# A fused attention, dense layer and mixture of experts on one core: two queues at the begin, and hidden tiles that run on across chunk seams

## The chip, the cores and the metric

The kernel runs on one core of one Trainium2 chip. The metric is the device time of one execution in microseconds; for the kernel before it is the median of three executions. The profile is one further execution with its own time.

## The reference, cut to what matters

```python
# attention, 2 batches x 8 heads, 768 rows, 64 dims, 6 bits per bucket
q_bucket = sum(((q @ proj) > 0) * 2**arange(6))      # k_bucket likewise
scores = where(q_bucket[:, None] == k_bucket[None, :], q @ k.T / 8, -1e9)
attn = exp(scores - scores.max(-1))
x = (attn / (attn.sum(-1) + 1e-9)) @ v               # heads side by side: 1536 x 512
# dense layer
h = x @ w_in                                         # 1536 x 2048
x = (h * sigmoid(h)) @ w_out                         # 1536 x 512
# mixture: rows with x @ w_skip > 0 go to the expert of their largest gate logit
out = x;  out[rows] = x[rows] + gate * (relu(x[rows] @ w1[e]) @ w2[e])
```

## The kernel before, in words

Each engine (TensorE = PE, VectorE = DVE, ScalarE = ACT, GpSimd = POOL, SyncE = SP) has its program written out by hand, and semaphores tie them together; no scheduler orders anything. Products keep nearly float32 precision by splitting each operand into a rounded high part (ACT casts it) and the low remainder (DVE or POOL subtracts), and by three matmuls: high by high, low by high, high by low.

**Attention** takes 16 heads as 8 pairs. Preparing a pair (`prep`, line 597) has four kinds of items: T transposes q or k on PE, and ACT (`split_high`) and DVE split it into `hi_rows` and `lo_rows`; J projects onto the bucket directions and DVE writes bucket rows of +-1 into `q_mask` and `k_mask`; M multiplies masks and features (line 630), 12 matmuls of 384 columns for a head, and DVE takes the maximum of each; MT transposes the row maxima (line 634), whose negative is the shift row. The operands of the scores are put together by transfers: SP copies features into the mask tiles (`spread_features`), bucket rows (`spread_query_masks`, `spread_key_masks`), high and low parts (`spread_parts`) and the shift row (`lay_shift`, line 387). For pair 0 the items up to the first head's MT run ahead of everything; those of later pairs are woven into the pair before. A pair then has 12 steps: four score matmuls (lines 648 and 651), two exponentials on ACT (`probs_hi`, line 935, and `probs`, line 937), the low part on POOL (line 1447; in the last pair on DVE, line 1161), and two steps later (`LAG = 2`) six value matmuls (line 669), which add to `value_ps`. Row sums are read off `value_ps` by ACT (`read_sums`), gathered by SP, inverted by DVE (`invert`), spread by SP, and DVE normalises (`normalise`, line 1183) during the next pair; ACT and POOL split the result into `xt_hi` and `xt_lo`.

**The dense layer** runs over three chunks of 512 tokens with 16 f tiles of 128 hidden features each. `hidden` (line 725) is 12 matmuls of 512 columns into one of two banks; ACT takes the sigmoid (line 996), DVE multiplies (`gf`, line 1237), ACT casts `g_hi` (line 999), DVE subtracts `g_lo` (line 1241), and `project` (line 736) is 12 matmuls into four accumulators. PE runs product n + 2 between the projects, so two hidden tiles are ahead, but within one chunk only: at a seam all of a chunk's projects come first, then the next chunk's first two products, and PE's next project waits for their `g`. The accumulators are copied into `y` behind the chunk's last project, half by ACT and half by DVE, and dot products with the gate rows (`spread_gate_row`, `gate_dot`) go along with the next chunk. Weights come from SP's loads, `wi_lo` and `wo_lo` from POOL (lines 1476 and 1480).

**The mixture** counts and routes rows, and runs 8 experts; behind them SP reads how many extra blocks are needed (`n_extra`, line 584) and branches (line 585). SP's begin and end read, with `load_qk` at line 343:

```python
sp.dma_start(proj2[0:D, :], proj).then_inc(proj_in, 16)   # line 438
sp.dma_start(proj2[D:P, :], proj).then_inc(proj_in, 16)
sp.dma_start(cst[:], const).then_inc(const_in, 16)
load_qk(0, first_in)
load_v(0)
spread_features(0, 0)
...
for b in range(XB):
    sp.wait_ge(res_out[b], 16 * (E // XB))
sp.wait_ge(plan_ready, 1)
count = sp.value_load(n_extra[0:1, 0:1], min_val=0, max_val=XTRA)
```

## Time and profile before

| | |
|---|---|
| median of 3 executions | 673.49 us (671.62 to 673.57) |
| the profiled execution, and the span in its profile | 673.61 us, 671.7 us |
| mean granted TensorE clock | 0.971 of full |
| PE busy, weight loads (PEld) | 629.1 us (94%), 555.6 us (83%) |
| DVE, ACT, POOL busy | 386.9 (58%), 370.0 (55%), 373.7 us (56%) |
| chain that ended last, by engine | PE 82%, DMA 6%, DVE 4% |
| transfers | 111.21 MB, mean 166 GB/s |

An engine's busy time counts its instructions alone, waits not. The chain that ended last is followed back from the last instruction through whatever released each step, so it says where time was spent that nothing hid. Sums in what follows are made against the profiled execution. In the trace's rows "SPq" is SP issuing a transfer, "PEld" a weight load, and a bracket at a row's end gives the idle time of that engine just before it, and what ended it.

### The profile page before, as it was taken

The page shows a single profiled execution, that of the slowest core. Times are in us where ns is not written, and L with a number is a line of the kernel's source. Part 1 is how long each engine was busy: PE and PEld are TensorE (multiplying, and loading weights), DVE is VectorE, ACT ScalarE, POOL GpSimd, SP SyncE. Part 2 cuts the span into 40 slices and gives each one's busy share as a digit, 9 for nine tenths or more (in the row PEclk, how much of TensorE's full clock was granted, in tenths as well). Part 3 has the DMA queues.
Part 4 walks back from the last instruction along what each step waited for, and adds up shares of the span by engine and source line. Part 5 has one row for each costly group of instructions (what it writes and reads, how often), then busy time and mean ns, then how long its engine had stood idle before and what let it go on. Part 6 is the DMA issues. An engine that isn't in the chain of part 4 may idle for free.

```text
span 671.7 us, 10907 instructions
## 1 busy us (share of the span) xinstructions
PE 629.1 (94%) x3324; PEld 555.6 (83%) x3324; DVE 386.9 (58%) x722; ACT 370.0 (55%) x571; POOL 373.7 (56%) x259
## 2 busy tenths in 40 slices
PE   4799999999999999999999999999999937999996
PEld 3688999999999988778887888877888737999995
DVE  6567777686767776343335774338773443454452
ACT  2266777777777778544445654456555431543540
POOL 3257888898989863465554555546555460322221
PEclk9599999999999999999999999999999967999999
DMA  6847787786969752344353545454354649799610
GB/s 145 175 98 170 163 196 156 170 188 140 223 135 206 157 136 56 102 125 125 111 162 119 158 128 164 138 194 135 132 176 136 218 173 317 274 371 339 243 44 25
DMA packets 97995, 111.21 MB, mean 166 GB/s; under 512 B 36883, under 2 KB 63731, under 8 KB 97968
## 3 DMA queue, kind: packets, MB, share of 16 engines
q1 hardware_dynamic: 96368, 107.78, 58.5%
q0 software_dynamic: 1600, 3.10, 1.2%
q8 instruction: 13, 0.21, 0.1%
q14 instruction: 14, 0.11, 0.1%
HBM read 76.24 MB, written 13.45 MB: 134 GB/s over the span
## 4 chain that ended last, share of the span: by engine, by line
PE 82%; DMA 6%; DVE 4%; issue 2%; ACT 2%; SPq 2%; POOL 1%; POOLq 0%; ACTq 0%; DVEq 0%
PE bank L732 17%; PE value_ps L669 12%; PE bank L853 9%; PE bank L865 7%; PE bank L741 6%; PE bank L743 6%; PE bank L742 6%; PE work_ps L630 5%; PE score_ps L648 5%; PE score_ps L651 4%; PE work_ps L618 2%; DMA q_lm<-shift_rows 1%; DVE half_max L1147 1%; DMA k_mask<-hi_rows 1%; DMA raw_k<-in_k 1%
## 5 line engine op out<-in xcount | busy, mean ns | idle before, releaser
L1447 POOL TENSOR_TENSOR probs_lo<-probs,probs_hi 128x772 fp32r<-128x772 f32 x84 | 159.6, 1902 | 49.3 <-ACT probs L937 49.0
L1480 POOL TENSOR_TENSOR wo_lo<-raw_rows,wo_hi 128x512 fp32r<-128x512 f32 x48 | 62.7, 1306 | 116.7 <-ACT wo_hi L992 116.7
L935 ACT ACTIVATE probs_hi<-score_ps 128x768 fp32r<-128x768 f32 x96 | 78.5, 817 | 63.5 <-PE score_ps L651 62.7
L1147 DVE TENSOR_REDUCE half_max<-work_ps 128x1 f32<-128x384 f32 x184 | 98.6, 554 | 25.5 <-PE work_ps L630 19.7
L1237 DVE TENSOR_TENSOR gf<-bank,sig 128x512 f32<-128x512 f32 x48 | 33.2, 691 | 96.6 <-ACT sig L996 96.6
L1476 POOL TENSOR_TENSOR wi_lo<-raw_rows,wi_hi 128x512 fp32r<-128x512 f32 x48 | 76.0, 1583 | 16.9 <-ACT wi_hi L958 13.2
L996 ACT ACTIVATE sig<-bank 128x512 f32<-128x512 f32 x48 | 28.7, 598 | 102.7 <-PE bank L732 102.6
L937 ACT ACTIVATE probs<-score_ps 128x768 f32<-128x768 f32 x96 | 77.8, 810 | 0.0
L741 PE MATMUL bank<-wo_hi,g_hi 128*128 128x512 f32 x188 | 73.7, 392 | 3.1 <-DVE g_lo L1241 2.5
L743 PE MATMUL bank<-wo_hi,g_lo 128*128 128x512 f32 x188 | 73.2, 389 | 0.0
L742 PE MATMUL bank<-wo_lo,g_hi 128*128 128x512 f32 x188 | 73.1, 389 | 0.0
L630 PE MATMUL work_ps<-k_mask,q_mask 76*128 76x384 f32 x184 | 66.9, 367 | 2.4 <-DMA k_mask<-k_mask 1.1
L669 PE MATMUL value_ps<-probs_hi,v_hi 128*128 128x386 f32 x192 | 67.2, 350 | 2.0 <-DVE un L1169 0.8
L669 PE MATMUL value_ps<-probs_lo,v_hi 128*128 128x386 f32 x192 | 66.7, 347 | 0.0
L669 PE MATMUL value_ps<-probs_hi,v_lo 128*128 128x386 f32 x192 | 65.6, 342 | 0.0
L1241 DVE TENSOR_TENSOR g_lo<-gf,g_hi 128x512 fp32r<-128x512 f32 x48 | 49.2, 1024 | 22.2 <-ACT g_hi L999 20.6
L651 PE MATMUL score_ps<-q_lm,k_mask 77*128 77x384 f32 x192 | 55.7, 349 | 0.0
L648 PE MATMUL score_ps<-q_hh,k_hl 128*128 128x384 f32 x192 | 52.3, 349 | 1.6 <-DMA q_lm<-shift_rows 1.2
L732 PE MATMUL bank<-xt_hi,wi_hi 128*128 128x512 f32 x192 | 51.5, 390 | 0.6 <-POOL wi_lo L1476 0.6
L732 PE MATMUL bank<-xt_lo,wi_hi 128*128 128x512 f32 x192 | 51.3, 389 | 0.0
L732 PE MATMUL bank<-xt_hi,wi_lo 128*128 128x512 f32 x192 | 51.3, 389 | 0.0
L1347 DVE TENSOR_TENSOR w_lo<-w_raw,w_hi 128x1024 fp32r<-128x1024 f32 x24 | 35.8, 1520 | 24.9 <-ACT w_hi L1060 20.8
(167 smaller groups left out, 1263.4 us busy)
## 6 DMA issues: line engine op xcount, KB each, us to landing
w_raw<-in_moe_w SPq DMA_DIRECT2D x8, 2048.0 KB, 9.8
raw_rows<-in_moe_w_in SPq DMA_DIRECT2D x48, 256.0 KB, 3.0
raw_rows<-in_moe_w_out SPq DMA_DIRECT2D x48, 256.0 KB, 2.6
w_raw<-in_moe_w SPq DMA_DIRECT2D x16, 512.0 KB, 3.7
w_more<-in_moe_w SPq DMA_DIRECT2D x4, 2048.0 KB, 10.7
q_hh<-hi_rows SPq DMA_DIRECT2D x32, 192.0 KB, 3.5
expert_rows<-pad_rows SPq DMA_DIRECT2D x19, 257.0 KB, 4.4
raw_q<-in_q SPq DMA_DIRECT2D x16, 192.0 KB, 4.1
```

Source lines behind the costliest of these rows:

```text
L630: last = pe.matmul(bank[:, 0:HALF], q_mask[a][0:SHIFT_ROW, x * P:(x + 1) * P], k_mask[u][a][0:SHIFT_ROW, cols], start=True, stop=True)
L648: pe.matmul(o[h], k_hl[u][a][:, keys], q_hh[u][a][:, cols[h]], start=True, stop=False)
L651: last = pe.matmul(o[h], k_mask[u][a][0:SHIFT_ROW + 1, keys], q_lm[u][a][0:SHIFT_ROW + 1, cols[h]], start=False, stop=True)
L669: last = pe.matmul(value_ps[:, h, 0:HALF + 2], w[u][:, s, :], e[:, h, :], start=(j == 0 and k_ == 0), stop=(j == KT - 1 and k_ == 2))
L732: last = pe.matmul(h_ps[s][:], w[:, s, d, :], x[:, d, tok], start=(k_ == 0), stop=(k_ == 3 * DT - 1))
L741: pe.matmul(acc_ps[t][:], g_hi[:, s, rows], wo_hi[:, s, :], start=f_is_first, stop=False)
L742: pe.matmul(acc_ps[t][:], g_hi[:, s, rows], wo_lo[:, s, :], start=False, stop=False)
L743: last = pe.matmul(acc_ps[t][:], g_lo[:, s, rows], wo_hi[:, s, :], start=False, stop=f_is_last)
L935: act.activation(probs_hi[s % RING][:, :, 0:HALF], score_ps[s % 2][:, :, 0:HALF], ACT.Exp, scale=float(D) ** -0.5)
L937: act.activation(probs[s % 2][:, :, 0:HALF], score_ps[s % 2][:, :, 0:HALF], ACT.Exp, scale=float(D) ** -0.5).then_inc(exp_done, 1)
L1147: dve.tensor_reduce(half_max[a][:, x, h:h + 1], ps, AX.X, ALU.max).then_inc(work_free, 1)
L1447: pool.tensor_tensor(probs_lo[s % RING][:], probs[s % 2][:], probs_hi[s % RING][:].bitcast(F32), ALU.subtract).then_inc(probs_ready, 1)
```

## The change

- **Begin.** SP's first transfers are q, k and v of pair 0; the constants and the projection go out on ACT's queue. Behind each of ACT's first four casts stands a copy of the first head's features into `q_mask` or `k_mask`, and the first mask product waits for these (`own_features`) and not for transfers. ACT's queue also issues the second head's feature copies, all mask copies and the second head's parts of pair 0.
- **Added matmuls.** `stay_busy` multiplies a tile of zeros (`spare`, bfloat16, 128 x 128) into a bank of `value_ps` that the first value products overwrite: 36 at PE's start, 24 ahead of the first mask product, 5 ahead of each of seven later items, 24 ahead of pair 0.
- **Last pair.** The first hidden product stands ahead of the last step's values; `normalise` and `split_x` of the pair before come two steps earlier; the last sums and values are read within f tile 0; DVE makes the first two `wo_hi`, and POOL both `wo_lo` ahead of the next `wi_lo`. SP loads weight tiles 2 and 3 (and 4) earlier.
- **Seams.** For chunks 1 and 2 the first product stands ahead of the chunk before's last project, and the second behind it; the copies into `y` move into the first f tile of the next chunk, and gate rows and dot products shift by one tile.
- **Count.** The load of `n_extra` moves ahead of the waits for the outputs.

```diff
 # SP
-            sp.dma_start(proj2[0:D, :], proj).then_inc(proj_in, 16)
-            sp.dma_start(proj2[D:P, :], proj).then_inc(proj_in, 16)
-            sp.dma_start(cst[:], const).then_inc(const_in, 16)
             load_qk(0, first_in)
             load_v(0)
-            spread_features(0, 0)
             spread_parts(0, 0, 0)
-            spread_query_masks(0, 0)
-            spread_key_masks(0, 0)
             lay_shift(0, 0, 0)
-            spread_parts(0, 0, 1)
...
             load_wi(2, 2, 0)
+            load_wi(3, 3, 1)
+            load_wo(2, 2, 0)
+            load_wo(3, 3, 1)
             gather_sums(PAIRS - 1)
...
+            sp.wait_ge(plan_ready, 1)
+            count = sp.value_load(n_extra[0:1, 0:1], min_val=0, max_val=XTRA)
             for b in range(XB):
                 sp.wait_ge(res_out[b], 16 * (E // XB))
-            sp.wait_ge(plan_ready, 1)
-            count = sp.value_load(n_extra[0:1, 0:1], min_val=0, max_val=XTRA)
 # PE
+            def stay_busy(count):
+                for _ in range(count):
+                    pe.matmul(value_ps[:, 0, 0:P], spare[:], spare[:], start=True, stop=True)
+            pe.wait_ge(spare_ready, 1)
+            stay_busy(36)
             pe.wait_ge(const_in, 16)
             for idx in range(AHEAD):
                 if idx == FIRST_AT[_J[0]]:
                     pe.wait_ge(proj_ready, 1)
+                if idx == FIRST_AT[_M[0]]:
+                    stay_busy(24)
+                if idx >= FIRST_AT[_M[6]]:
+                    stay_busy(5)
                 prep(0, 0, idx)
+            stay_busy(24)
...
-            for s in range(STEPS - LAG, STEPS):
-                for _ in values(PAIRS - 1, 1, s):
-                    pass
+            for _ in values(PAIRS - 1, 1, STEPS - 2):
+                pass
+            pe.wait_ge(work_free, NI * PAIRS)
+            pe.wait_ge(x_ready, 2 * PAIRS)
+            hidden(0, 0, 0)
+            for _ in values(PAIRS - 1, 1, STEPS - 1):
+                pass
             for c in range(NCH):
-                pe.wait_ge(x_ready, 2 * PAIRS + (2 if (c + 1) * CH > S else 0))
                 n = FT * c
-                hidden(n, c, 0)
+                if c:
+                    pe.wait_ge(x_ready, 2 * PAIRS + 2)
+                    hidden(n, c, 0)
+                    project(n - 1, False, True, 1)
                 hidden(n + 1, c, 1)
...
-                if not last:
-                    project(FT * c + FT - 1, False, True, 1)
 # ACT
+            act.dma_start(cst[:], const).then_inc(const_in, 16)
+            act.dma_start(proj2[0:D, :], proj).then_inc(proj_in, 16)
+            act.dma_start(proj2[D:P, :], proj).then_inc(proj_in, 16)
             for idx in range(NTI):
                 split_high(0, idx)
+                _, _, x, h = item_of(0, idx)
+                own = q_mask[0] if x == "q" else k_mask[0][0]
+                act.wait_ge(hi_ready, idx + 1)
+                cols = slice(h * HALF, (h + 1) * HALF)
+                act.copy(own[0:D, cols], hi_rows[0:D, "qk".index(x), cols].bitcast(F32)).then_inc(own_features, 1)
+            features_to(act, 0, 1)
+            act.wait_ge(work_free, at(0, "J", 0, "q", 1) + 1)
+            query_masks_to(act, 0)
+            act.wait_ge(work_free, at(0, "J", 0, "k", 1) + 1)
+            key_masks_to(act, 0)
             split_values(0, 0)
+            parts_to(act, 0, 1)
             pair(0, 0, None, first=True)
 # DVE, and ACT's half alike with t in range(0, TT, 2)
                     for j in range(DOT_TILES):
-                        f_tile(FT * c + j, j % 2, (E + 1) * (c - 1) + j if j <= E else None)
+                        f_tile(FT * c + j, j % 2, (E + 1) * (c - 1) + j - 1 if j else None)
+                        if j == 0:
+                            dve.wait_ge(out_done, FT * c + 2)
+                            for t in range(1, TT, 2):
+                                dve.tensor_copy(y[:, TT * (c - 1) + t, 0:DM], acc_ps[t][:]).then_inc(y_dve, 1)
```

At the program's begin, SP's queue issued these before (each row one transfer or several alike; `raw_q` and `raw_k` are pair 0's q and k, `proj` and `cst` the constants):

```order
L438 DMA proj<-in_proj 64x6
L439 DMA proj<-in_proj 64x6
L440 DMA cst<-in_const 128x366
L343 DMA raw_q<-in_q 128x6x64 x2
L343 DMA raw_k<-in_k 128x6x64 x2
L346 DMA raw_v<-in_v 128x2x384
L350 DMA q_mask<-hi_rows 64x768
L350 DMA k_mask<-hi_rows 64x768
```

and issues these now,

```order
L371 DMA raw_q<-in_q 128x6x64 x2
L371 DMA raw_k<-in_k 128x6x64 x2
L374 DMA raw_v<-in_v 128x2x384
L339 DMA q_hh<-hi_rows 64x768 x2
L339 DMA k_hl<-hi_rows 64x768
L339 DMA q_lm<-lo_rows 64x768
L339 DMA k_hl<-lo_rows 64x768
L401 DMA q_lm<-shift_rows 1x6x128
```

while ACT's queue now begins with the following (before it held no transfer and only the four casts of line 923):

```order
L1007 DMA cst<-in_const 128x366
L1008 DMA proj<-in_proj 64x6
L1009 DMA proj<-in_proj 64x6
L951 ACT_TABLE_LOAD
L951 CAST hi_rows<-work_ps 128x384
L1016 CAST q_mask<-hi_rows 64x384
...
L339 DMA q_mask<-hi_rows 64x768
L339 DMA k_mask<-hi_rows 64x768
L356 DMA q_lm<-q_mask 12x768 x2
L356 DMA q_mask<-q_mask 12x768
L360 DMA k_mask<-k_mask 13x768
L958 CAST v_hi<-raw_v 128x6x64 x2
```

The three small loads and the copies of features and masks went from SP to ACT, the first head's features became ACT copies, and SP's parts (`q_hh`, `k_hl`, `q_lm`) follow straight behind v.

On PE, from the last projection of pair 0 to its first score matmul, before:

```order
L623 MATMUL work_ps<-hi_rows,proj_lo 128x384
L624 MATMUL work_ps<-lo_rows,proj_hi 128x384
L630 MATMUL score_ps<-k_mask,q_mask 128x384 x4
L630 MATMUL work_ps<-k_mask,q_mask 128x384 x2
L630 MATMUL score_ps<-k_mask,q_mask 128x384 x4
L630 MATMUL work_ps<-k_mask,q_mask 128x384 x2
L634 MATMUL score_ps<-cst,row_max 6x128
L630 MATMUL work_ps<-k_mask,q_mask 128x384 x3
```

and now:

```order
L636 MATMUL work_ps<-lo_rows,proj_hi 128x384
L727 MATMUL value_ps<-spare 128x128 x24
L645 MATMUL score_ps<-k_mask,q_mask 128x384 x4
L645 MATMUL work_ps<-k_mask,q_mask 128x384 x2
L727 MATMUL value_ps<-spare 128x128 x5
L645 MATMUL score_ps<-k_mask,q_mask 128x384
L727 MATMUL value_ps<-spare 128x128 x5
...
L727 MATMUL value_ps<-spare 128x128 x5
L649 MATMUL score_ps<-cst,row_max 6x128
L727 MATMUL value_ps<-spare 128x128 x24
L645 MATMUL work_ps<-k_mask,q_mask 128x384 x3
```

The matmuls of `spare` stand ahead of, between and behind the mask products; the cut rows repeat the pair of five and one.

On PE at a chunk's end, before, project 15 and then the products of tiles 16 and 17 and project 16:

```order
L741 MATMUL bank<-wo_hi,g_hi 128x512
L742 MATMUL bank<-wo_lo,g_hi 128x512
L743 MATMUL bank<-wo_hi,g_lo 128x512
L732 MATMUL bank<-xt_hi,wi_hi 128x512 x4
L732 MATMUL bank<-xt_lo,wi_hi 128x512 x4
L732 MATMUL bank<-xt_hi,wi_lo 128x512 x4
L732 MATMUL bank<-xt_hi,wi_hi 128x512 x4
L732 MATMUL bank<-xt_lo,wi_hi 128x512 x4
L732 MATMUL bank<-xt_hi,wi_lo 128x512 x4
L741 MATMUL bank<-wo_hi,g_hi 128x512
```

and now, from the product of tile 16 through project 15 to the product of tile 17 and project 16:

```order
L754 MATMUL bank<-xt_hi,wi_hi 128x512 x4
L754 MATMUL bank<-xt_lo,wi_hi 128x512 x4
L754 MATMUL bank<-xt_hi,wi_lo 128x512 x4
L763 MATMUL bank<-wo_hi,g_hi 128x512
...
L763 MATMUL bank<-wo_hi,g_hi 128x512
L764 MATMUL bank<-wo_lo,g_hi 128x512
L765 MATMUL bank<-wo_hi,g_lo 128x512
L754 MATMUL bank<-xt_hi,wi_hi 128x512 x4
...
L754 MATMUL bank<-xt_hi,wi_lo 128x512 x4
L763 MATMUL bank<-wo_hi,g_hi 128x512
```

Project 15 now stands between the two products of the next chunk, where both products stood behind it.

## Rows read from the trace of the kernel before

**Rows 1.** The page: granted TensorE clock in tenths, 40 equal slices.
```profile
PEclk9599999999999999999999999999999967999999
```

**Rows 2.** Chain of waits, 0 to 66 us: start us, us, what.
```profile
3.27 3.93 DMA raw_q<-in_q
...
15.36 5.07 DVE half_max L1147 x11
...
57.94 3.30 DMA q_lm<-shift_rows
```

**Rows 3.** Timeline, 0 to 25 us: start, us, instruction [idle before].
```profile
0.72 0.60 SPq L438 DMA_DIRECT2D proj<-in_proj  x1
...
2.62 1.29 SPq L343 DMA_DIRECT2D raw_q<-in_q  x2
...
7.24 0.42 DVE L1121 TENSOR_TENSOR proj_lo<-proj_f,proj_hi 128x256 fp32r<-128x256 f32 x1
...
7.34 1.51 PE L618 MATMUL work_ps<-cst,raw_q 128*128 128x128 f32 x6 [7.34 <-DMA raw_q<-in_q]
...
8.24 0.48 ACT L923 CAST hi_rows<-work_ps 128x384 fp32r<-128x384 f32 x1 [6.24 <-PE work_ps L618]
...
12.75 1.30 DVE L1144 TENSOR_SCALAR k_mask<-work_ps,cst 45x384 fp32r<-45x384 f32 x2
...
14.91 0.94 PE L630 MATMUL score_ps<-k_mask,q_mask 76*128 76x384 f32 x4 [2.05 <-DMA k_mask<-hi_rows]
...
22.09 0.70 SPq L387 DMA_DIRECT2D q_lm<-shift_rows  x1
...
24.66 0.84 PE L648 MATMUL score_ps<-q_hh,k_hl 128*128 128x384 f32 x2
```

**Rows 4.** By stretch: busy of five engines, granted clock, DMA share, GB/s.
```profile
14.90:17.90 3.00, 2.90 (x11) 1.80 (x11) 2.54 (x6) 0.00 (x0) 0.00 (x0) 1.00 1.02 222
...
24.60:34.70 10.10, 10.09 (x32) 9.58 (x32) 4.92 (x9) 4.54 (x6) 5.51 (x3) 0.50 0.99 203
```

**Rows 5.** Chain of waits, window 262 to 300 us.
```profile
291.11 2.72 PE bank L732 x12
```

**Rows 6.** Timeline, 524 to 575 us, PE.
```profile
545.09 0.51 PE L772 MATMUL bank<-routed,ones_bf 128*128 128x32 bf16 x12
```

**Rows 7.** The page's costliest groups of instructions: busy, mean ns | idle before.
```profile
L1447 POOL TENSOR_TENSOR probs_lo<-probs,probs_hi 128x772 fp32r<-128x772 f32 x84 | 159.6, 1902 | 49.3 <-ACT probs L937 49.0
...
L935 ACT ACTIVATE probs_hi<-score_ps 128x768 fp32r<-128x768 f32 x96 | 78.5, 817 | 63.5 <-PE score_ps L651 62.7
```

**Rows 8.** Timeline, 262 to 292 us, of PE, SP, DVE and POOL.
```profile
268.13 0.44 PE L669 MATMUL value_ps<-probs_hi,v_hi 128*128 128x386 f32 x1 [0.82 <-DVE probs_lo L1161]
...
270.37 1.15 SPq L393 DMA_DIRECT2D sums<-den  x2
...
275.44 0.47 PE L741 MATMUL bank<-wo_hi,g_hi 128*128 128x512 f32 x1 [0.49 <-DVE g_lo L1241]
...
281.34 1.15 DVE L1183 SCALAR_TENSOR_TENSOR xf<-un,rden 128x384 f32<-128x384 f32 x2 [3.08 <-DMA rden<-inverse_rows]
...
284.36 1.99 POOL L1455 TENSOR_TENSOR xt_lo<-xf,xt_hi 128x384 fp32r<-128x384 f32 x2
...
288.09 0.50 PE L741 MATMUL bank<-wo_hi,g_hi 128*128 128x512 f32 x1 [0.62 <-POOL wo_lo L1480]
```

**Rows 9.** Timeline, 352 to 378 us, PE at the first seam of two chunks.
```profile
364.24 1.07 PE L732 MATMUL bank<-xt_hi,wi_lo 128*128 128x512 f32 x4
...
365.81 0.47 PE L741 MATMUL bank<-wo_hi,g_hi 128*128 128x512 f32 x1 [0.50 <-DVE g_lo L1241]
...
366.12 0.39 PE L742 MATMUL bank<-wo_lo,g_hi 128*128 128x512 f32 x1
```

**Rows 10.** Lines 584 and 585: ns min/median/max, first and last start us.
```profile
L584 SPq TENSOR_LOAD <-n_extra x1: 497/497/497, 670.4 to 670.4; - x1
...
L585 SPq COMPARE_BRANCH  x1: 50/50/50, 671.3 to 671.3; - x1
```

More of the change, by code:

```diff
@@ L787, in _ @@
                     pe.wait_ge(y_dve, 2 * c)
-                    project(n, True, False, 0)
+                project(n, True, False, 0)
                 def tiles(n):
@@ L1018, in spread_gate_row, with f_tile, turned_back @@
                 act.copy(row_ps[k % 2][:], gate_rows[k % (E + 1)]).then_inc(gate_row_ready, 1)
+            def f_tile(n, turn, s, more, gate_row=None, begin=False):
+                act.wait_ge(h_full, n + 3)
+                act.activation(sig[:, s, :], h_ps[s][:], ACT.Sigmoid).then_inc(sig_ready, 1)
+                if begin and s == 0:
+                    read_sums(PAIRS - 1, 1, 1)
+                if not begin:
+                    split_wo(n, turn, s)
+                act.wait_ge(h_free, n + 3)
+                act.copy(g_hi[:, s, :], gf[:, s, :]).then_inc(g_hi_ready, 1)
+                if gate_row is not None:
+                    spread_gate_row(gate_row)
+                if more:
+                    split_wi(n + 2, turn + 1, s)
+            for s in (0, 1):
+                f_tile(s, 0, s, True, begin=True)
+            for h in (0, 1):
+                split_x(PAIRS // 2 - 1, PAIRS - 1, 1, h)
+            def turned_back(t):
+                act.wait_ge(turn_full, t + 1)
+                act.copy(yt[:, t, :], last_turn_ps[t][:]).then_inc(turn_free, 1)
             def exponentials_of(g):
@@ L1040, in _ @@
                     act.activation(table[:], cst[:, 0:1], ACT.Exp)
-                    break
-                act.wait_ge(out_done, FT * (c + 1) + 2)
-                for t in range(0, TT, 2):
-                    act.copy(y[:, TT * c + t, 0:DM], acc_ps[t][:]).then_inc(y_act, 1)
-                spread_gate_row((E + 1) * c)
             for t in range(0, TT, 2):
@@ L1201, in pair, with split_wo @@
                         low_exponentials(p, s)
-                    if s in (STEPS - 3, STEPS - 2) and not first:
-                        normalise(p - 1, 1 - u, s - STEPS + 3)
+                    of_x = s - (STEPS - 5 if last else STEPS - 3)
+                    if of_x in (0, 1) and not first:
+                        normalise(p - 1, 1 - u, of_x)
+                    if s in (STEPS - 3, STEPS - 2) and last:
+                        split_wo(s - STEPS + 3)
                     if s == LAG + 1 and not first:
                         invert(p - 1)
+            def split_wo(s):
+                dve.wait_ge(raw_out_in[s], 16)
+                dve.tensor_copy(wo_hi[:, s, :], raw_out[:, s, :]).then_inc(wo_hi_ready, 1)
             dve.wait_ge(const_in, 16)
@@ L1325, in _ @@
                         f_tile(FT * NCH - 2 + s, s)
-                    break
-                dve.wait_ge(out_done, FT * (c + 1) + 2)
-                for t in range(1, TT, 2):
-                    dve.tensor_copy(y[:, TT * c + t, 0:DM], acc_ps[t][:]).then_inc(y_dve, 1)
                 if c == 0:
@@ L1488, in _ @@
                 low_wo(s, s)
+            for s in (0, 1):
                 low_wi(s + 2, s)
```

91 lines of the change are left out of this document (48 added, 43 removed).

## The prediction

> **What bounds the kernel.** I read the clock line of the page first, then the chain of waits, then the timeline around each place that the diff touches. The clock line [rows 1] is full except in the second slice and around slice 33; the change reaches only the former. PE works nearly without a break in between, so what can be won is its idle time and its half-speed time.
>
> The begin is a chain [rows 2, 3]: SP issues three small loads from 0.72 on, q only at 2.62; the second half of q lands 3.93 us after its issue at 3.27, and PE transposes at 7.34. DVE writes the last bucket rows of `k_mask` at 12.75 to 14.05, but PE's first mask matmul starts at 14.91: it waited 2.05 us, at the end for the k features that SP copies. DVE then takes the row maxima at 5.07/11 = 0.46 us each, the shift row goes out at 22.09, the first score runs at 24.66. The granted clock was full to 17.9, though DVE's pace left PE a matmul only every 0.46 us; from there it was half [rows 1, 4], and rose only after some 10 us of matmuls end to end: 32 in 10.1 us, 0.316 each. Full clock gives 2.72/12 = 0.227 us for 512 columns [rows 5], so 0.170 for these 384.
>
> **A, the first score.** Without the three loads ahead of it q lands 2.62 - 0.72 = 1.9 us earlier, at 5.3, and k likewise. DVE's projection chain (done at 7.24 + 0.42 = 7.66 [rows 3]) starts later by at most one issue, 0.6 us, since its loads are now ACT's second and third: low parts can start at 7.7 to 8.3, where before they waited for the first cast's end at 8.24 + 0.48 = 8.7. ACT makes an own copy behind each cast, eight operations at 0.48 us from an estimated 6.2 on, so the last cast ends near 9.7 and, a cast's length later, the last low part near 10.3. Four bucket-row operations at 1.30/2 = 0.65 follow: 12.9, against 14.05. The mask matmul starts there, for `own_features` is long counted: 14.91 - 12.9, 2.0 us earlier. Maxima, transpose and shift row keep their durations, so the shift row goes out near 20.1. Before, it was in flight for 24.66 - 22.09 = 2.6 us at most, with few transfers beside it; now ACT's five loads of the second head's parts run beside it, and a shift row beside busy transfers took 3.30 [rows 2]. The first score comes at 22.7 to 23.4: A is 1.3 to 2.0, I take 1.6.
>
> The transfer engines were full at 14.9 to 17.9 (share 1.02 [rows 4]). The Trainium skill, "DMA: Bandwidth & Descriptors", section "Issuing engines are not separate DMA queues", speaks against a second queue: transfers of all issuers interleave on the same 16 engines, and only issue time is saved. The row with share 1.02 agrees; by that rule alone A would sit at its lower end and the sum at 663.5. A stays between the ends because four feature copies shrink to two.
>
> The moved issues: ACT issues 14 DMAs ahead of its first exponential (three loads, two feature copies, four mask copies, five part copies), at some 0.7 us each like SP's [rows 3]; the last goes out near 20. `v_hi` moves behind the mask copies, to about 16, and its first reader is a value matmul near 27 (23 and the 4.2 under B). SP's loads for the next pair move up with the shift row. All of it costs nothing as long as the first score comes after 20; if ACT were later than that, each further issue would delay the first exponential by 0.7.
>
> **B, the clock.** The change adds 36 + 24 + 7 x 5 + 24 = 119 matmuls of 128 columns, and no row shows one of this form. Twelve bf16 matmuls of at most 40 columns took 0.51 us, 0.042 each [rows 6]; six float32 transposes of 128 columns took 1.51, 0.25 each [rows 3]. The row of 384 columns, a third of which is 0.105 at half and 0.057 at full clock, lies between and is nearest; I take it. Then 36 run from 1.0 to 4.9, before q is there; 24 fill PE's wait for DVE's bucket rows; 5 with a mask matmul are 5 x 0.057 + 0.17 = 0.46, just DVE's pace; the last 24 (1.4 us) lie in the flight of the shift row. At full clock they cost nothing, and PE has no stretch with little work left before the first pair. If the clock stays, the 32 matmuls save 32 x (0.316 - 0.170) = 4.7 us. Not all of it arrives: the first value matmul waits for scores (0.7), two exponentials of 0.82 and POOL's low part of 1.90 [rows 7], 4.2 us, where PE at full clock would be there after 17 matmuls, 2.9. B is 4.7 - 1.3 = 3.4, with 2.5 to 4.7 as bounds; half-clock operation of the added ones would take 1.9 us off, the case below.
>
> **C, the last pair and the first f tiles.** Before, PE waited 0.82 us (268.13 [rows 8]) for the last low part, which stood behind a normalisation on DVE, and 0.49 for `g_lo` at project 0 (275.44): with the slower start of a first matmul, some 1.5 us. Now normalise and split sit two steps earlier, and f tile 0's first product fills the place before the last six value matmuls. PE, estimated: values to 267.2, product 0 (2.72) to 269.9, values (six at some 0.18) to 271.0, product 1 to 273.75, project 0 at 273.9. The next `w_in` and `w_out` loads no longer queue on SP behind the inverse, so the second pair of products finds its weights. But the last sums are read behind those late values, at 272.1 and not 270.37: gathering, inverting and spreading them took 281.34 - 270.37 = 11.0 us, of which I estimate 1.5 as the inverse's wait for its turn on DVE, which goes. So the last x halves are normalised from 281.7 on, no earlier than before. ACT and POOL split them ahead of f tile 2: `xt_lo` could start 284.36 - 281.34 = 3.0 us behind the normalise and took 1.99, then `wo_lo` until 288.09. ACT's weight split no longer stands ahead of its `xt_hi`, so 3.0 becomes 1.1 (a half normalised, a half cast): 281.7 + 1.1 + 2.0 + 1.7 = 286.5. That `wo_lo` is what is late next: project 2 near 286.4 to 286.5, not 288.09. C is 1.65; 3.3 if that chain were free, 0.6 if the spreading takes a microsecond longer.
>
> **D, two seams.** Each had two waits for `g_lo`, at the last project of a chunk and the first of the next. All four look like the one at 365.81 [rows 9]: the third run of four matmuls began at 364.24, so the fifth and sixth starts behind it were due 0.227 x 5 = 1.14 later; the sixth came at 366.12, so 1.88 - 1.14 = 0.74 were lost, of which 0.50 shows as idle. Now product 0 of the next chunk stands ahead of the last project and product 1 behind it, 2.7 us each, and both `g_lo` are ready some 2 us before PE asks. New is PE's wait for the y copies: accumulators done at an estimated 361.9, copies until 363.4 (ACT's gate row ahead of them included), PE back only at 364.4. D is 4 x 0.74 = 2.96; I take 2.9, with 2.4 as the lower bound.
>
> **E, the count.** SP loads the count at 670.4 and branches at 671.3 [rows 10], behind its wait for the last output. Ahead of that wait it is hidden: 0.9.
>
> **The sum.** 1.6 + 3.4 + 1.65 + 2.9 + 0.9 = 10.45. The profiled execution took 673.61 (span 671.7 and 1.9 around it), 0.1 above the median of 673.49: 673.61 - 10.45 = 663.2.
>
> **Rivals.**
> - *The clock falls all the same.* It fell with a matmul every 0.46 us and 2.05 us of idleness before them; zeros as operands, or a gap of 1 us left in the flight of the shift row, could let it fall again. Against it: PE now runs there almost without gaps. B is then 0, the last 24 take 24 x 0.105 = 2.5, A sinks to 1.0: 673.6 - 6.45 = 667.2.
> - *The x halves eat C.* If the spreading lands 1.7 us later, project 2 stays where it was: 664.9.
> - *Slower: the added matmuls stand in the way.* At the 0.25 us of a transpose, 36 end at 10, 2.7 after PE's old start; 24 add 6 us where 2 were free; 35 make the maxima phase 11 us, not 6; 24 more take 6 against a flight of 2.6. The first score is then 16 us late: 673.6 + 16 - 5.4 = 684. It decides from about 0.15 us each on; the 384-column row speaks against it.
> - *No effect*, if the begin swaps one wait for another and the seams wait for y instead: 672 to 675.
>
> **How the numbers follow.** Forecast 0.62, clock falls 0.18, x halves 0.09, in the way 0.07, no effect 0.04. The forecast alone: all lower bounds give 666, all upper ones 659.7, which won't come together, so 660.7 to 666. The range reaches on to the second case: 660.7 to 667.6. A measurement can tell about 0.3% (2 us) from no change: faster 0.89, same 0.04, slower 0.07.
>
> **What would show it.** Right: first mask matmul near 13 with no wait for a copy, full clock between 15 and 35, first score near 23, the 32 matmuls behind it in 6 to 7 us, project 0 straight behind product 1, no wait for `g_lo` at a seam, no count load at SP's end. Wrong: half clock between 18 and 35, added matmuls still running when q has landed, ACT issuing copies when the first score is done, PE waiting for y at the seams.

## The result, and the profile after

| | before | after |
|---|---|---|
| median of 4 executions each | 672.89 us (671.62 to 673.57) | 665.63 us (664.06 to 666.82) |
| ratio, 95% interval | | 0.9889 (0.9863 to 0.9916) |
| profiled execution, span | 673.61, 671.7 us | 664.06, 662.2 us |
| mean granted clock | 0.971 | 0.981 |

The forecast was 663.2 us in a range of 660.7 to 667.6. The medians moved by 7.3 us where 10.45 were forecast; the profiled execution after, the fastest of its four, moved by 9.55. Six later executions of the same kernel (the control, below) moved by 6.3. The page after, its busy times and its clock [rows 1]:

```profile
PE 629.7 (95%) x3443; PEld 559.3 (84%) x3443; DVE 388.2 (59%) x725; ACT 371.1 (56%) x573; POOL 370.1 (56%) x259
...
PEclk9899999999999999999999999999999967999999
```

The second slice went from 5 tenths to 8, not to 9. The timeline of the begin answers to [rows 3]:

```profile
0.97 4.02 PE L727 MATMUL value_ps<-spare 128*128 128x128 bf16 x36 [0.97 <-DVE spare L1154]
...
5.69 0.84 PE L630 MATMUL work_ps<-cst,raw_q 128*128 128x128 f32 x6 [0.69 <-DMA raw_q<-in_q]
...
10.92 1.51 PE L727 MATMUL value_ps<-spare 128*128 128x128 bf16 x24
...
12.70 0.93 PE L645 MATMUL score_ps<-k_mask,q_mask 76*128 76x384 f32 x4 [0.26 <-DVE k_mask L1188]
...
19.16 0.37 PE L649 MATMUL score_ps<-cst,row_max 128*6 128x128 f32 x1 [1.72 <-DVE row_max L1199]
...
19.32 2.76 PE L727 MATMUL value_ps<-spare 128*128 128x128 bf16 x24
...
19.87 0.85 SPq L401 DMA_DIRECT2D q_lm<-shift_rows  x1
...
23.46 0.59 PE L663 MATMUL score_ps<-q_hh,k_hl 128*128 128x384 f32 x2
```

q is transposed at 5.69 and not 7.34, the first mask matmul stands at 12.70 with no wait for a copy, and the shift row goes out at 19.87, 2.2 us earlier. But 24 matmuls of zeros took 1.51 us at 10.92 and 2.76 at 19.32. The view by stretch (as [rows 4]: busy of PE, weight loads, DVE, ACT, POOL, then clock, DMA share, GB/s) says why:

```profile
16.00:19.00 3.00, 1.44 (x18) 1.07 (x17) 2.97 (x8) 0.87 (x2) 1.94 (x2) 1.00 0.94 178
...
19.00:22.00 3.00, 2.84 (x26) 2.81 (x27) 0.29 (x2) 0.00 (x0) 0.00 (x0) 0.50 1.02 211
...
25.00:32.00 7.00, 5.40 (x29) 4.48 (x28) 4.67 (x10) 5.24 (x8) 5.46 (x3) 1.00 0.46 100
```

PE idled 1.72 us ahead of the transpose of the row maxima (19.16), and from 19.0 to 22.4 the clock was half. PE did not wait for the shift row here: its own half-speed work ended last ahead of the first score. In 25 to 32 it is full, where before it was half [rows 4]. The timeline around the last pair answers to [rows 8]:

```profile
261.50 0.45 PE L684 MATMUL value_ps<-probs_hi,v_hi 128*128 128x386 f32 x1 [0.50 <-DVE probs_lo L1205]
...
269.27 0.39 PE L763 MATMUL bank<-wo_hi,g_hi 128*128 128x512 f32 x1
...
276.55 1.15 DVE L1227 SCALAR_TENSOR_TENSOR xf<-un,rden 128x384 f32<-128x384 f32 x2 [3.92 <-DMA rden<-inverse_rows]
...
281.70 0.47 PE L763 MATMUL bank<-wo_hi,g_hi 128*128 128x512 f32 x1 [1.39 <-DVE g_lo L1294]
```

Project 0 (269.27) follows product 1 without a wait. A shorter wait for the low part stands one step earlier (261.50), and project 2 (281.70) now waits 1.39 us. At the seams nothing waits. By the view of waits (us in total, times, longest), PE waited four times for `g_lo` at 300 us and later before, of which [rows 9] shows one; now its only wait from 300 to 530 us stands behind the last seam. Before and after:

```profile
PE bank L741 <- DVE g_lo L1241: 2.0, 4, 0.5
```

```profile
PE bank L835 <- issue: 0.5, 1, 0.5
```

The count is loaded at 628.9, and SP branches at 661.2 [rows 10]:

```profile
L594 SPq TENSOR_LOAD <-n_extra x1: 497/497/497, 628.9 to 628.9; - x1
...
L597 SPq COMPARE_BRANCH  x1: 50/50/50, 661.2 to 661.2; - x1
```

By stage, from the first starts of the lines concerned in each trace (us; the control is the changed kernel run once more, below; each row starts where the one above it ends):

| from, to | before | after | control | forecast of the gain |
|---|---|---|---|---|
| begin to first score (A) | 24.66 | 23.46 | 23.36 | 1.6 |
| to the second head's row-maximum transpose (B) | 11.6 | 8.4 | 10.1 | 3.4 |
| to the last pair's last one | 207.1 | 206.3 | 206.4 | none |
| to project 2 of the dense layer (C) | 44.8 | 43.6 | 43.6 | 1.65 |
| to the last project in chunk 3's loop (D) | 245.0 | 242.3 | 242.3 | 2.9 |
| to the end (E) | 138.6 | 138.2 | 138.4 | 0.9 |

Such first and last starts (the last two columns ahead of the forms; ns min/median/max before them) are, in the profile after, for the row-maximum transposes and the projects:

```profile
L649 PE MATMUL work_ps<-cst,row_max x15: 269/271/275, 31.8 to 238.1; 128*6 128x128 f32 x15
...
L763 PE MATMUL bank<-wo_hi,g_hi x188: 389/389/467, 269.3 to 524.0; 128*128 128x512 f32 x188
```

### The profile page after: what moved, and what is told of

Read it like the earlier page. It is cut to its first block, busy times and chain, and to the rows that moved or that the text cites. A ratio compares the mean times of both kernels' runs of the same rounds, so it can differ in the third digit from the quotient of the medians.

```text
span 662.2 us, 11134 instructions
## 1 busy us (share of the span) xinstructions
PE 629.7 (95%) x3443; PEld 559.3 (84%) x3443; DVE 388.2 (59%) x725; ACT 371.1 (56%) x573; POOL 370.1 (56%) x259
## 3 DMA queue, kind: packets, MB, share of 16 engines
q10 hardware_dynamic: 962, 1.72, 1.2%
## 4 chain that ended last, share of the span: by engine, by line
PE 55%; issue 20%; POOL 13%; DMA 4%; DVE 4%; ACT 1%; POOLq 1%; SPq 0%; ACTq 0%; DVEq 0%
PE value_ps L684 13%; PE bank L881 9%; POOL wo_lo L1532 7%; PE bank L893 7%; PE work_ps L645 5%; POOL wi_lo L1528 5%; PE score_ps L663 5%; PE score_ps L666 4%; PE bank L754 3%; DMA q_lm<-shift_rows 1%; PE work_ps L630 1%; DVE half_max L1191 1%; PE bank L763 1%; PE bank L765 1%; PE bank L764 1%
## 5 line engine op out<-in xcount | busy, mean ns | idle before, releaser
L1528 POOL TENSOR_TENSOR wi_lo<-raw_rows,wi_hi 128x512 fp32r<-128x512 f32 x48 | 71.3, 1485 | 37.8 <-ACT wi_hi L986 35.6
L645 PE MATMUL work_ps<-k_mask,q_mask 76*128 76x384 f32 x184 | 64.8, 354 | 1.7 <-DVE half_max L1191 1.1
L666 PE MATMUL score_ps<-q_lm,k_mask 77*128 77x384 f32 x192 | 54.3, 341 | 0.0
```

The costliest lines, as they stand in the source:

```text
L645: last = pe.matmul(bank[:, 0:HALF], q_mask[a][0:SHIFT_ROW, x * P:(x + 1) * P], k_mask[u][a][0:SHIFT_ROW, cols], start=True, stop=True)
L666: last = pe.matmul(o[h], k_mask[u][a][0:SHIFT_ROW + 1, keys], q_lm[u][a][0:SHIFT_ROW + 1, cols[h]], start=False, stop=True)
L1528: pool.tensor_tensor(wi_lo[:, s], raw_in[:, s], wi_hi[:, s].bitcast(F32), ALU.subtract).then_inc(wi_ready, 1)
```

## The experiments

All are edits of the changed kernel unless said otherwise; each was timed against the kernel before (medians 672.7 to 673.2 us in the three groups). The control ran in the first group only (with the runs without zeros, with more zeros and with the seams as before), so other runs are set against it by their ratios. Not tested by themselves: the new order at the begin, the count's move, and which of the 119 matmuls of zeros are needed.

### The changed kernel again

> The changed kernel as it is, beside the other runs. Its first four executions spread from 664.06 to 666.82 us at mean clocks from 0.983 to 0.977. Theory 'the clock at the begin decides the spread': the half-speed stretch behind the 1.7 us in which PE waits for the row maximum lasts longer in some executions; a second profile then shows either the same stretch (some 3 us, time near 664) or a longer one (time near 666 to 667). Rival 'something else varies': the time differs by over 1 us while the stretch at half speed is the same. Ratio to the kernel before: 0.987 to 0.991.

666.89 us (666.06 to 669.11), ratio 0.9919 (0.9903 to 0.9936); its profiled execution took 666.06. The timeline of its begin:

```profile
19.60 0.85 SPq L401 DMA_DIRECT2D q_lm<-shift_rows  x1
...
23.36 0.58 PE L663 MATMUL score_ps<-q_hh,k_hl 128*128 128x384 f32 x2 [1.45 <-DMA q_lm<-shift_rows]
```

and two stretches, as above:

```profile
19.00:22.00 3.00, 2.44 (x28) 1.85 (x28) 1.35 (x4) 0.00 (x0) 0.00 (x0) 1.00 1.00 209
...
25.00:32.00 7.00, 6.99 (x23) 6.43 (x22) 3.56 (x8) 3.78 (x6) 5.48 (x3) 0.53 0.44 89
```

Here the clock stayed full to 24.8, and PE waited 1.45 us for the shift row; then it was half until 31.6, in the first pair. The table shows the price: stage B 1.7 us longer than in the profile after, every other stage within 0.2. So 1.7 of the 2.0 us between these two executions of one kernel come from where the half-speed stretch falls: over the zeros, where it costs little, or over the first pair. The prediction's first rival was half of the truth.

Over the ten executions of the changed kernel, the two at a mean clock of 0.981 and 0.983 took 664.1 and 664.8 us, and the eight at 0.976 to 0.979 took 666.1 to 669.1. That fits a half-speed stretch over the first pair in most of them, but only two of the ten were profiled.

### Without the matmuls of zeros

```diff
-            stay_busy(36)
...
-                if idx == FIRST_AT[_M[0]]:
-                    stay_busy(24)
-                if idx >= FIRST_AT[_M[6]]:
-                    stay_busy(5)
...
-            stay_busy(24)
```

> All 119 matmuls of zeros are left out, all else as in the changed kernel. Theory 'they hold the clock' (term B of the prediction): without them the clock falls to half near 16 to 18 us and stays there for some 10 us of the first pair, as before the change; the first score may come up to 1 us earlier, since nothing stands ahead of it, but the first pair ends 2.5 to 4 us later: 2 to 3.5 us more in all, ratio 0.992 to 0.995. Rival 'the begin alone keeps the clock up, the zeros are only in the way': the clock falls no longer than now, the first score comes 1 us earlier, ratio 0.986 to 0.988. Rival 'they do nothing either way': same as the control within 0.5 us.

668.48 us (667.46 to 669.94), ratio 0.9933 (0.9917 to 0.9949), 1.6 us above the control; the intervals overlap, so the time alone shows nothing. The trace shows more, by stretch:

```profile
16.00:19.00 3.00, 0.60 (x2) 0.19 (x1) 2.96 (x8) 0.68 (x2) 1.94 (x2) 0.60 1.02 182
...
25.00:32.00 7.00, 6.99 (x23) 6.48 (x22) 3.35 (x6) 4.54 (x6) 3.78 (x3) 0.50 0.51 98
```

Half speed from 16.6 to 33.6, as long as before the change, and stage B takes 11.3 us, where the changed kernel takes 8.4 or 10.1: the early begin alone does not hold the clock, and with the zeros the stretch is shorter. The zeros cost little: without them the first score came at 24.1, later than with them, as it too waits for the shift row (2.5 us). One thing was not expected. At project 2 PE waited longer, and then the clock fell again, by the timeline and by stretch:

```profile
286.13 0.67 PE L757 MATMUL bank<-wo_hi,g_hi 128*128 128x512 f32 x1 [2.20 <-DVE g_lo L1288]
```

```profile
286.00:290.00 4.00, 3.87 (x10) 3.09 (x11) 2.23 (x2) 1.21 (x3) 4.00 (x3) 0.57 0.52 142
```

### The zeros alone, on the kernel before

```diff
+            pe.wait_ge(spare_ready, 1)
+            stay_busy(36)
...
+                if idx == FIRST_AT[_M[0]]:
+                    stay_busy(24)
+                if idx >= FIRST_AT[_M[6]]:
+                    stay_busy(5)
                 prep(0, 0, idx)
+            stay_busy(24)
```

> The kernel before the change with the 119 matmuls of zeros at the same places, and nothing else. Theory 'they work by filling PE's idle time, whatever the queues do': the half-speed stretch, 17 us before, shrinks to 3 to 7 us or goes, the first score stays within 0.6 us of 24.7, and the second head's row maxima are transposed at 33 to 34.5 instead of 36.2: 1.5 to 3.2 us below the kernel before, ratio 0.995 to 0.998. Rival 'only with the early begin': PE's wait of 2 us for feature copies is filled by 24 x 0.063 = 1.5 us alone, the clock falls near 18 as before and stays down, ratio 0.999 to 1.002.

669.76 us (668.74 to 675.43), ratio 0.9968 (0.9951 to 0.9985): by the ratio 2.2 us below the kernel before, by the medians 3.3. By stretch:

```profile
12.00:16.00 4.00, 4.00 (x35) 3.84 (x35) 2.63 (x5) 0.00 (x0) 1.63 (x2) 0.76 0.91 207
...
25.00:32.00 7.00, 5.98 (x33) 5.35 (x32) 4.81 (x9) 4.48 (x7) 4.66 (x3) 1.00 0.97 201
```

The clock fell early, from 7.1 to 13.9, behind 2.75 us of idleness between the first 36 and q's arrival, and was full in the first pair; stage B took 8.3 us, the second head's transpose came at 33.1 and not 36.2. So B is 3.2 to 3.3 us where the stretch misses the first pair, and needs nothing of the other edits.

### More zeros ahead of the row maximum

```diff
-                    stay_busy(5)
+                    stay_busy(30 if idx == FIRST_AT[_MT[0]] else 5)
```

> 30 instead of 5 matmuls of zeros ahead of the transpose of the row maxima, so that PE is busy while it waits 1.7 us for them. Theory 'that idle time is what lets the clock fall': the clock then stays full through 25 us, the 24 matmuls of zeros behind take 1.5 us and not 2.8, the first score comes near 22.3 instead of 23.5, and the time is 1 to 1.5 us below the control, with a smaller spread. Rival 'the clock falls whatever zeros run': half speed from about 19 us on all the same, and the added ones (25 x 0.063 = 1.6 us at full, 2.6 at half speed) push the transpose back: same as the control or up to 1 us slower. Rival 'the shift row's flight binds': the clock stays up, but the first score waits for its transfer and comes at 23 or later; gain under 0.5 us.

665.74 us (664.22 to 667.20), ratio 0.9895 (0.9878 to 0.9913), 1.15 us below the control, with intervals that overlap. The timeline, and a stretch of the first pair:

```profile
19.29 1.50 PE L727 MATMUL value_ps<-spare 128*128 128x128 bf16 x24
...
23.88 0.59 PE L663 MATMUL score_ps<-q_hh,k_hl 128*128 128x384 f32 x2 [1.64 <-DMA q_lm<-shift_rows]
```

```profile
25.00:32.00 7.00, 5.68 (x30) 4.72 (x28) 4.93 (x10) 5.21 (x8) 5.46 (x3) 1.00 0.46 96
```

Full clock through the first pair, and stage B 8.4 us. But the first score came no earlier: with the zeros done in 1.50 us, PE waits 1.64 for the shift row. The third expectation holds for A: the flight binds. The spread did not shrink. And 1.64 us of idleness were not followed by a fall, where 1.45 were in the control.

### The second head's copies behind the shift row

```diff
 # ACT
-            parts_to(act, 0, 1)
 # SP
             lay_shift(0, 0, 0)
+            parts_to(sp, 0, 1)
             load_qk(pair_heads(0, 1))
```

> The changed kernel with the second head's five part copies of pair 0 issued by SP behind the first shift row, as before the change, and not by ACT ahead of it. Theory 'the shift row queues behind these copies': it was in flight for 3.7 us in the control (issue at 19.60, first score at 23.36 with 1.45 us of waiting) against at most 2.6 before the change; now the row lands 1 to 1.5 us earlier, the first score comes at 22.0 to 22.5, and the time falls by about 1 us: ratio 0.988 to 0.991 where the control had 0.992. Rival 'the flight is the flight': first score at 23 or later, same as the control. Rival 'the second head is late instead': its first score (about 40 us) or pair 1's loads wait, no gain.

664.18 us (663.41 to 668.77), ratio 0.9893 (0.9866 to 0.9919), an interval that overlaps the control's. The shift row and the first score, and the stretch between:

```profile
19.80 0.85 SPq L401 DMA_DIRECT2D q_lm<-shift_rows  x1
...
21.95 0.55 PE L664 MATMUL score_ps<-q_hh,k_hl 128*128 128x384 f32 x2
```

```profile
19.00:22.00 3.00, 2.34 (x29) 2.02 (x30) 1.26 (x4) 0.00 (x0) 0.00 (x0) 1.00 0.07 15
```

With the transfer engines at a share of 0.07 and not 1.00 in that stretch, score follows issue by 2.15 us, not 3.76. That is what A lost: five copies of 192 KB on ACT's queue ahead of a 3 KB row on SP's. But the gain did not last: the second head's transpose came at 30.3, 3.2 us ahead of the control (1.4 from the earlier score, 1.8 from the clock, which stayed full), the last pair's at 238.9, only 1.0 ahead. Pair 1's q and k now stand behind the copies, and PE waited for k and for a shift row, by the view of waits from 16 to 58 us:

```profile
PE score_ps L664 <- DMA q_lm<-shift_rows: 0.9, 1, 0.9
...
PE work_ps L631 <- DMA raw_k<-in_k: 0.4, 1, 0.4
```

From 58 to 245 us it waited for shift rows hardly longer than the control; that run's line, then the control's:

```profile
PE score_ps L664 <- DMA q_lm<-shift_rows: 1.6, 2, 1.4
```

```profile
PE score_ps L663 <- DMA q_lm<-shift_rows: 1.4, 4, 0.5
```

These waits are 1.5 us of the 2.2 that the pairs took longer than in the control.

### The seams as before

```diff
                 if c:
                     pe.wait_ge(x_ready, 2 * PAIRS + 2)
                     hidden(n, c, 0)
-                    project(n - 1, False, True, 1)
...
+                if not last:
+                    project(FT * c + FT - 1, False, True, 1)
```

with the copies into `y`, the gate rows and the dot products put back too.

> The two seams as before the change (all projects of a chunk, then the copies into y, then two products); begin, last pair and count as changed. Theory 'D': four waits for g_lo come back, 0.74 us each, 2.96 us more than the control, ratio up by 0.0044. Rival 'the seams were covered anyway': under 1 us more. The trace tells it too: four waits of 0.5 us ahead of projects, or none.

668.10 us (665.62 to 672.55), ratio 0.9931 (0.9905 to 0.9957): 1.2 us above the control and not 3, with an interval that holds both. The view of PE's waits in the dense layer shows the four back,

```profile
PE bank L763 <- DVE g_lo L1298: 2.0, 4, 0.5
```

and stage D at 244.9 us against 242.3: 2.7. The stage behind it was 0.8 shorter than the control's. There the clock is half around PE's wait for the first rows, for 17.1 us here and 20.5 in the control, and that stretch ended 29.7 us behind the last project here, 31.5 in the control. Over all profiles without added zeros there, those with 17.1 us took 137.2 to 137.8 from the last project to the end, those of changed kernels with 20.5 took 137.9 to 138.4: 0.6 us more on the mean, which none of the edits set.

### The last x halves behind f tile 3

```diff
 # DVE; ACT's and POOL's split_x likewise
             f_tile(1, 1)
-            for h in (0, 1):
-                normalise(PAIRS - 1, 1, h)
...
+                if c == 0:
+                    for s in (0, 1):
+                        f_tile(2 + s, s)
+                    for h in (0, 1):
+                        normalise(PAIRS - 1, 1, h)
```

> The changed kernel with the last pair's x halves (normalise on DVE, split_x on ACT and POOL) behind f tiles 2 and 3 instead of ahead of tile 2; they are needed only for tile 16. Theory 'the x halves are what is late at project 2': in the control PE waits 1.4 to 1.8 us there for g_lo (2.2 without the zeros, and then the clock fell to half for some 3 us behind it). The wait goes, project 2 starts straight behind its product, and the time is 1.5 to 2.3 us below the changed kernel: ratio 0.986 to 0.989. Rival 'a weight is late next': project 2 or 4 then waits 0.5 us or more for wo_lo or wi_lo, gain under 1 us. Rival 'the x halves come too late': PE waits at tile 16; excluded by some 70 us between.

663.69 us (663.20 to 663.92), ratio 0.9871 (0.9855 to 0.9887): 3.2 us below the control by the ratio, with intervals apart; it is the best version of this study, and all its four executions lie below all ten of the changed kernel. PE's waits from 245 to 300 us, in the control and then in this kernel:

```profile
PE bank L763 <- DVE g_lo L1294: 1.5, 1, 1.5
PE value_ps L684 <- DVE un L1213: 0.8, 2, 0.5
PE value_ps L684 <- DVE probs_lo L1205: 0.5, 1, 0.5
```

```profile
PE value_ps L684 <- DVE un L1215: 0.8, 2, 0.5
PE value_ps L684 <- DVE probs_lo L1207: 0.5, 1, 0.5
```

Project 2 follows project 0 by 10.9 us, where the control takes 12.5. That is 1.6, and it is what the edit is shown to be worth. Another 1.0 between the two traces lies behind the last project, 137.4 us against 138.4, where this edit changes nothing and half speed lasted 17.1 and not 20.5 us; it may be chance. The begin still had its half-speed stretch over the first pair (24.2 to 31.0). That the clock can no longer fall behind project 2's wait, as it did in the run without zeros and, with zeros, in that with the filled wait before the experts (at 286.6, behind 1.9 us of waiting), may be part of it; one trace cannot tell.

### The low parts of the last steps

```diff
 # w_out by ACT: its casts behind ACT's last exponentials
-                        split_wo(s - STEPS + 3)
 # split later: ACT's x halves one step later
-                    of_x = s - (STEPS - 4 if last else STEPS - 2)
+                    of_x = s - (STEPS - 3 if last else STEPS - 2)
```

> The changed kernel with the first two wo_hi casts on ACT, behind its last exponentials, and not on DVE between the last low parts. Theory 'DVE's casts (1.24 and 1.51 us) delay the low parts of the last steps': the 0.5 us that PE waits for probs_lo ahead of the second last values goes, project 0 starts 0.6 us earlier against the last row maximum's transpose (31.1 us behind it in the control, 30.5 then), and the time falls by 0 to 0.6 us, since the x halves still bind project 2. Rival 'then the weights are late': project 0 waits for wo_lo, 0.5 us or more, no gain.

> The changed kernel with ACT's split of the x halves in the last pair one step later, so that the cast of the second half no longer waits 0.5 us for DVE's normalisation ahead of an exponential. Theory 'that wait on ACT is what delays the low parts': the 0.5 us that PE waits for probs_lo ahead of the second last values goes (it stayed when DVE's two casts were taken away), project 0 starts 0.5 us earlier against the last row maximum's transpose (30.6 us behind it, not 31.1); the time falls by at most 0.5 us since project 2 is bound by the last x halves. Rival 'the first product then waits for xt_lo': project 0 no earlier.

The first: 667.34 us, 0.9923 (0.9909 to 0.9938), and PE's wait for the low part is as it was. The second: 666.80 us, 0.9918 (0.9904 to 0.9932), no shorter in time either, but the wait is gone. That line of the first, then the whole list of the second (245 to 300 us):

```profile
PE value_ps L684 <- DVE probs_lo L1207: 0.5, 1, 0.5
```

```profile
PE bank L763 <- DVE g_lo L1294: 1.5, 1, 1.5
PE value_ps L684 <- DVE un L1213: 0.8, 2, 0.4
```

In the second, project 0 stands 30.7 us behind the last row-maximum transpose, where the control has 31.1. So DVE's added casts were innocent: ACT waits for DVE's normalised half ahead of an exponential, and the low part behind that comes late. Project 2 too stands 0.4 us nearer to that transpose (43.2 against 43.6). The executions spread over 3.7 us and cannot show so little.

### Three edits together, and the wait before the experts

```diff
             last_logit(3).then_inc(logit_full, 1)
+            stay_busy_late(30)
             ranks_of(1)
+            stay_busy_late(165)
...
             turn_rows(0, 0, 0)
+            stay_busy_late(8)
```

This is the edit of the second and third run; the zeros go to a bank of `moe_ps` that is not yet in use.

> The changed kernel with three edits together: 30 matmuls of zeros ahead of the first row-maximum transpose, the second head's part copies behind the first shift row, the last x halves behind f tiles 2 and 3. Theory 'three separate losses': full clock until the experts, first score near 22, no wait at project 2, time 661 to 662.5, ratio 0.982 to 0.985, all executions within 1.5 us. Rival 'the begin is given back in the pairs' (the run with the part copies moved had its second head's transpose 2 us earlier than the one with more zeros, yet its last one only 0.4 us earlier): only the x halves count, 663 to 664, ratio 0.986 to 0.988.

> The changed kernel with more matmuls of zeros where PE waits before the experts: 30 ahead of the ranks (2.1 us of waiting), 165 ahead of the first rows (11.3 us), 8 behind their transposes. The clock was half there for some 20 us, and expert 0's first product, 64 matmuls, took 9.91 us where those of the later experts take 7.14. Theory 'idle time alone lets the clock fall': it stays full, that product takes 7.1 to 7.3, and the time falls by 2.5 to 3.3 us: ratio 0.004 to 0.005 below the changed kernel's. Rival 'the weights bind': the later experts then wait for their loads and nothing is gained. Rival 'the zeros are in the way': they end after the rows have landed (195 x 0.063 = 12.3 us at full speed, 20 at half), 0 to 7 us slower.

> The three edits and the filled wait before the experts together. If the losses are separate, the gains add: 658 to 660 us, ratio 0.978 to 0.981. If one covers another, it is no faster than the better of the two runs.

664.80 us (663.35 to 668.55), 665.11 (663.21 to 669.59) and 666.92 (664.48 to 669.15); ratios 0.9891 (0.9867 to 0.9915), 0.9889 (0.9872 to 0.9905) and 0.9914 (0.9894 to 0.9934). Nothing adds up. The three edits gave a first score at 22.1 and full clock, but the pairs took 209.6 us from the second head's transpose to the last one, 3.1 more than in the control; PE waited 1.2 of it for pair 1's k (waits from 16 to 58 us):

```profile
PE work_ps L631 <- DMA raw_k<-in_k: 1.2, 1, 1.2
```

so the rival of the first expectation named the cause, though its time (663 to 664 us) was missed too: not even the gain of the x halves is left in the median. In the wait before the experts the zeros did raise the clock, and expert 0's first product (10.29 us in the control) got shorter, by the timeline of the second run (its profiled execution was the slowest of five):

```profile
539.29 3.36 PE L868 MATMUL bank<-spare 128*128 128x128 bf16 x30
...
542.85 9.37 PE L868 MATMUL bank<-spare 128*128 128x128 bf16 x165
...
555.99 9.03 PE L888 MATMUL bank<-xst,w_raw 128*128 128x128 f32 x64 [0.31 <-ACT xst L1115]
```

But the 30 ahead of the ranks ran at half speed, 3.36 us where 2.1 were free, and made the routing 1.1 us later; and the 165 ended 2.4 us before the rows came, behind which the clock fell once more. From the last project to the end this run took 138.3 us, like the control. Other numbers of zeros there are left open.

## Why the prediction was right, and where it was not

**Faster, and in the range**: all five places are there, and no term came out with the wrong sign. The sum of 10.45 us was too large against the medians, by 3.2, and against the control's by 4.2. The first median, 665.6, still lies in the range of the forecast alone (to 666); the control's, 666.9, lies in the part of the range that the rival with the falling clock added, so luck in which executions were timed decides between the two.

**A, mis-sized** (1.6 forecast, 1.2 and 1.3 measured). The mask matmul came 2.2 us earlier, a little more than the 2.0 of the working. The step that failed is the flight of the shift row. A was taken between a flight of 2.6 us and one of 3.30 "because four feature copies shrink to two"; in the control the row was in flight for 3.5 us, by the chain of waits, and the score stood 3.76 behind its issue. The run with the copies behind the shift row showed the price, 1.6 us from issue to score. In the profile after, the flight did not bind: there the half-speed zeros cost as much. The page on transfers that was weighed there (the Trainium skill, "DMA: Bandwidth & Descriptors", "Issuing engines are not separate DMA queues") fits: the issue moved to another engine, the traffic stayed, with a share of 1.00 to 1.02 from 19 to 22. The changed kernel's pairs gave nothing of its earlier begin back (206.3 and 206.4 us against 207.1); in the run with the copies behind they gave back 2.2 us, for which the sum had no term.

**B, right in size where the clock held, not in certainty.** 3.2 us in the profile after, 3.3 with the zeros alone, against 3.4 forecast; 128 columns took 1.51/24 = 0.063 us at full clock, where a third of the 384-column row gave 0.057. The step that failed is "PE has no stretch with little work left before the first pair": 1.7 us ahead of the row maximum and up to 1.9 ahead of the first score were left. In the control the clock fell behind the latter, and B was 1.5. "The clock falls all the same" had been given 0.18; it happened in part: in six of the nine profiles with these 119 zeros, the edited kernels' among them, half speed lay over the first pair. The wait for the shift row goes with it: of the twelve profiles with zeros, it lay there in six of the seven in which PE waited 1.3 us or more for the first shift row, and in none of the five in which it did not wait. So the late row that cost A seems to have cost B too; that is a count over different kernels, not a test.

The working also read the clock as full from the start. The trace's records of the granted clock begin only at 11.1 us before and at 5.3 after, and the view prints 1.00 until then; the paces say half: the first 36 zeros took 4.02/36 = 0.112 us each, and q's six transposes took 1.51 us before and 0.84 behind the zeros. The price used for those 36 (0.105) was right all the same. The rival "in the way" took its 0.25 us from that slow begin, and its four delays add up to 15 us, not 16.

**C, mis-sized** (1.65 forecast, 1.2 measured). Of the two waits, the one at project 0 went, the one for the low part shrank from 0.82 to 0.50 us, since ACT now waits for the normalised half (shown by the run that splits later). Project 2 is late for the reason given, the x halves ahead of f tile 2; but the order was taken as POOL's (`wo_lo`), while PE waited for `g_lo`: ACT's sigmoid of tile 2 stood behind the casts of the x halves. To see that tile 16 is their first reader would have given the better version.

**D, right**: 2.7 measured, and 2.7 lost when undone, by the traces; the medians cannot show it. Forecast was 2.9. PE did not wait for the copies into `y`.

**E, mis-sized** (0.9 forecast, 0.4 and 0.2 measured). SP's branch came 1.0 us earlier against each trace's last matmul, as worked out; but before, the span ended 0.4 us behind it (671.7 against 671.3), and now 1.0 (662.2 against 661.2), so something else ends it. The step that failed is that SP alone ends the program. The source line at which every engine's program ends shows POOL in the profile after:

```profile
L139 POOLq DRAIN x1: 2735/2735/2735, 659.3 to 659.3; - x1
```

This drain ends at 662.0, 0.6 us behind SP's own (661.4); before, it ended at 671.15 and SP behind it. So at most 0.4 of the 0.9 could arrive, and against the last matmul the end did come 0.4 earlier in both profiles; the control lost 0.2 of it ahead of there.

The terms of the profile after (1.2, 3.2, 1.2, 2.7, 0.4) and 0.8 in the pairs, where shift rows are waited for now more, now less, make its 9.5 us. With the control's B, 1.5, they make 7.8 against its 7.5 in span, and the medians moved by 7.3 and 6.3.

## What to carry to other kernels

Work without use can keep TensorE's clock up, but it is worth only what the stretch behind it has to do at that clock, and one gap left open may undo it; look at several executions, since a single profile shows one of the outcomes. Before a small transfer on the critical path, look at what all queues have issued ahead of it, not at its own queue. When a wait ahead of a stage goes, ask for the first reader of everything that stands in front of the stage's first work: what is read 14 tiles later belongs behind it.

## What the runs showed of the hardware that was not expected

The granted clock fell from 2.4 to 1.2 GHz behind idle stretches of PE of 1.45 us (control), 1.72 (the profile after) and 2.75 (zeros alone), but not behind each: not after 1.64 in the run with more zeros, and the control's own wait of 1.70 for the row maximum left it full, where the same wait in the profile after did not. Once low it stayed so for 3.4 us (19.0 to 22.4 in the profile after), 6.8 us (control) or 17.1 us (without zeros) with PE at work for part or all of it; what sets the length was not found. One program differs in this from execution to execution. Whether that is all of the spread stays open: the profile of the run with more zeros had the clock full in the first pair, and its six executions spread over 3 us at mean clocks from 0.978 to 0.985.
